# First MLP: the lowest score level from token rows, and levels two and three from one load of pair-scaled keys

### What is the reference?

```python
for t in range(S):
    kt, vt, rt = (k[:, :, t], v[:, :, t], r[:, :, t])
    cur = np.einsum('bhd,bhe->bhde', u[None] * kt, vt)
    y[:, :, t] = np.einsum('bhd,bhde->bhe', rt, state + cur)
    state = w[None, :, :, None] * state + np.einsum('bhd,bhe->bhde', kt, vt)
x = y.transpose(0, 2, 1, 3).reshape(B * S, H * D)
h = x @ w_in                                     # first MLP
x = (np.maximum(h, 0.0) + alpha * np.minimum(h, 0.0)) @ w_out
h = x @ w_in2                                    # second MLP
sp = np.where(h > 20.0, h, np.log1p(np.exp(np.minimum(h, 20.0))))
return (h * np.tanh(sp)) @ w_out2
```

### What was edited?

From chunk 5 on (`c >= by_token`), the scores of a unit are formed otherwise.

- Level 0 (a key and the query just behind it) leaves TensorE. The host also stores the queries shifted by one token (`following`); SyncE loads them into `near`, GpSimd multiplies them by the keys, VectorE sums each head's 48 products into `beside`, and two copies under the level-0 mask place them.
- All keys are scaled by their place in their pair (the scaling of level 1). One weight load of those keys meets three sets of queries, 96 columns: those of level 1, those of level 2 and a third set, the level-2 queries with two more steps of decay (`power[..., 2:6]`). In level 2 a block of four keys is two pairs: the pair next to the queries takes the level-2 set, the farther pair takes the third one, and a sixth mask (`widen_mask`) picks the latter.
- Levels 3, 4 and 5 stay as they were. `near` and `key_table` use the space of power tables that are free by then.

```diff
--- before.py
+++ after.py
...
         padded = result[:, 1:3, 0:2 * KT * HALF].rearrange("p e (q k n) -> p e q k n", q=2, k=KT)
-        k_size = 2 * (LEVELS - 1) * 2 * CHUNK
+        k_size = (LEVELS - 1) * 2 * CHUNK
         q_size = k_size // 2
-        sizes = (k_size, q_size, 4 * FEATURES, 4 * FEATURES, 6 * PAIRS * CHUNK, 4 * FEATURES)
+        sizes = (2 * (k_size + q_size), 4 * FEATURES, 4 * FEATURES, 6 * PAIRS * CHUNK, 4 * FEATURES)
         arena = sb("arena", [P, sum(sizes)])
         starts = [sum(sizes[:i]) for i in range(len(sizes) + 1)]
-        keys, queries, k_state, v_state, rk_rows, rk_tok = (arena[:, a:b] for a, b in zip(starts, starts[1:]))
-        keys_flat = keys
-        keys = keys.rearrange("p (x l n) -> p x l n", x=2, l=LEVELS - 1)
-        queries = queries.rearrange("p (x l n) -> p x l n", x=2, l=LEVELS - 1)
+        scaled, k_state, v_state, rk_rows, rk_tok = (arena[:, a:b] for a, b in zip(starts, starts[1:]))
+        scaled = scaled.rearrange("p (x n) -> p x n", x=2)
+        all_keys = scaled[:, :, 0:k_size]
+        keys = all_keys.rearrange("p x (l n) -> p x l n", l=LEVELS - 1)
+        key_slot = {1: 0, 3: 1, 4: 2, 5: 3, 2: 4}
+        queries = scaled[:, :, k_size - CHUNK:].rearrange("p x (l n) -> p x l n", l=LEVELS)
         k_state = k_state.rearrange("p (r e h d) -> p r e h d", r=2, e=2, h=H)
         v_state = v_state.rearrange("p (r e h d) -> p r e h d", r=2, e=2, h=H)
         rk_rows = rk_rows.rearrange("p (r v a t) -> p r v a t", r=2, v=3, a=PAIRS)
...
         power = sb("power", [P, 2, PAIRS, HALF])
         power_far = sb("power_far", [P, PAIRS, 2, HALF])
         power_rev = sb("power_rev", [P, PAIRS, CHUNK])
+        near = power_rev.rearrange("p a t -> p (a t)")[:, 0:FEATURES]
+        key_table = power[:, 1, :, 0:QUARTER]
         power_tok = sb("power_tok", [P, PAIRS, 2, D])
         bonus_tok = sb("bonus_tok", [P, FEATURES])
-        mask = sb("mask", [P, LOW, CHUNK // 2], I8)
+        mask = sb("mask", [P, LOW + 1, CHUNK // 2], I8)
         ident = sb("ident", [P, P])
         zero = sb("zero", [P, 1])
         w_pow = sb("w_pow", [P, LEVELS + 1, 2, PAIRS])
         neg_slope = sb("neg_slope", [P, STEPS])
         diag = sb("diag", [P, 2, H])
+        beside = sb("beside", [P, 2, H])
         u_rows = sb("u_rows", [P, PAIRS, 2])
         half = sb("half", [P, 1])
         shift = sb("shift", [P, 1])
...
             return banks.rearrange("p q (u n) -> p (q u) n", u=2)[:, :, l * QUARTER:(l + 1) * QUARTER]
+        def wide_scores(banks):
+
+            return banks.rearrange("p q (u n) -> p (q u) n", u=2)[:, :, 0:3 * QUARTER]
+
         third = KT * CHUNK
         per_chunk = 16 * 2
...
                 last = scale_query_level(engine, par, x, l, early)
             return last
+        def scale_wide_queries(engine, par, x):
+
+            pairs = slice(2 * x, 2 * x + 2)
+            src = rk_rows[0:ROWS, par, 0, pairs].rearrange("p a (i b m) -> p a i b m", b=2, m=4)[:, :, :, 1]
+            dst = queries[0:ROWS, x, 0].rearrange("p (a i m) -> p a i m", a=2, m=4)
+            return engine.tensor_tensor(dst, src, spread(power[0:ROWS, 0, pairs, 2:6], 2, CHUNK // 8), ALU.mult)
+
+        def scale_all_keys(engine, par, x):
+
+            pairs = slice(2 * x, 2 * x + 2)
+            src = rk_rows[0:ROWS, par, 1, pairs].rearrange("p a (i m) -> p a i m", m=2)
+            dst = keys[0:ROWS, x, key_slot[1]].rearrange("p (a i m) -> p a i m", a=2, m=2)
+            return engine.tensor_tensor(dst, src, spread(key_table[0:ROWS, pairs, QUARTER - 2:QUARTER], 2, CHUNK // 2),
+                                        ALU.mult)
+
         def scale_query_level(engine, par, x, l, early):
             pairs = slice(2 * x, 2 * x + 2)
             m = 1 << l
             src = rk_rows[0:ROWS, par, 0, pairs].rearrange("p a (i b m) -> p a i b m", b=2, m=m)[:, :, :, 1]
-            dst = queries[0:ROWS, x, l - 1].rearrange("p (a i m) -> p a i m", a=2, m=m)
+            dst = queries[0:ROWS, x, l].rearrange("p (a i m) -> p a i m", a=2, m=m)
             table = fwd_table if early else power[:, 0]
             return engine.tensor_tensor(dst, src, spread(table[0:ROWS, pairs, 0:m], 2, CHUNK // (2 * m)), ALU.mult)
...
             pairs = slice(2 * x, 2 * x + 2)
             m = 1 << l
             src = rk_rows[0:ROWS, par, 1, pairs].rearrange("p a (i b m) -> p a i b m", b=2, m=m)[:, :, :, 0]
-            dst = keys[0:ROWS, x, l - 1].rearrange("p (a i b m) -> p a i b m", a=2, b=2, m=m)[:, :, :, 0]
-            table = rev_table if early else power_rev[:, :, CHUNK - QUARTER:CHUNK]
+            dst = keys[0:ROWS, x, key_slot[l]].rearrange("p (a i b m) -> p a i b m", a=2, b=2, m=m)[:, :, :, 0]
+            table = rev_table if early else key_table
             return engine.tensor_tensor(dst, src, spread(table[0:ROWS, pairs, QUARTER - m:QUARTER], 2,
                                                          CHUNK // (2 * m)), ALU.mult)
...
                 reached(sp, kstate_done, 2 * (c - 1))
                 first = 0 if c >= by_token else 1
                 sp.dma_start(rk_tok[:, c % 2, first:2], rkv[c, :, first:2]).then_inc(rk_in[c % 2], 16)
+
+            def load_near(c):
+
+                reached(sp, s_beside, c - by_token)
+                sp.dma_start(near[:], rkv[c, :, 3]).then_inc(near_in, 16)
             def load_v(c):
...
                 load_v(c)
             for i in range(RAW, RAW + SPARE):
                 load_weights(i)
+            sp.wait_ge(key_table_in, 1)
+            sp.wait_ge(s_ptr, 1)
+            load_near(by_token)
             load_rk(CHUNKS_PER_TILE + 2)
+            load_near(by_token + 1)
             for i in range(RAW + SPARE, RAW + SPARE + 3):
                 load_weights(i)
...
                 fill_holes(sp, c - 2)
                 load_far(c)
                 load_v(c)
+                if c + 1 < CHUNKS:
+                    load_near(c + 1)
                 for i in behind:
                     load_weights(i)
             for c in range(CHUNKS - 2, CHUNKS):
...
                     nc.gpsimd.affine_select(out=v, in_=v, pattern=pattern, base=base, channel_multiplier=sign,
                                             compare_op=ALU.is_ge, fill=0.0).then_inc(s_masks, 1)
+            def widen_mask():
+
+                v = mask[:, LOW].rearrange("p (i m) -> p i m", m=4)
+                nc.gpsimd.affine_select(out=v, in_=v, pattern=[[-8, CHUNK // 8], [0, 4]], base=0, channel_multiplier=1,
+                                        compare_op=ALU.is_ge, fill=0.0).then_inc(wide_mask, 1)
+                pool.wait_ge(wide_mask, 1)
+                nc.gpsimd.affine_select(out=v, in_=v, pattern=[[8, CHUNK // 8], [0, 4]], base=1, channel_multiplier=-1,
+                                        compare_op=ALU.is_ge, fill=0.0).then_inc(wide_mask, 1)
+
             def keys_of(c, par, x):
                 reached(pool, score_done, 2 * c + x - 1)
                 if isinstance(c, int) and c == CHUNKS_PER_TILE + 1:
                     pool.wait_ge(key_done, 2 * c)
-                for l in range(1, LEVELS):
+                    pool.wait_ge(key_table_in, 1)
+                scale_all_keys(nc.gpsimd, par, x)
+                for l in range(3, LEVELS):
                     last = scale_key_level(nc.gpsimd, par, x, l, False)
                 last.then_inc(key_done, 1)
             def queries_of(c, par, x):
                 reached(pool, score_done, 2 * c + x - 1)
+                if not isinstance(c, int) or c >= by_token:
+                    scale_wide_queries(nc.gpsimd, par, x)
                 scale_queries(nc.gpsimd, par, x).then_inc(q_done[x], 1)
             def rows_for_state(c, par, uses, x):
...
                 pool.wait_ge(rk_in[par], 16 * uses)
                 reached(pool, s_diag, c)
+                pool.wait_ge(near_in, 16 * (c + 1 - by_token))
+                nc.gpsimd.tensor_tensor(near[:], near[:], rk_tok[:, par, 1], ALU.mult).then_inc(s_near, 1)
                 nc.gpsimd.tensor_tensor(ruk[:], rk_tok[:, par, 0], rk_tok[:, par, 1], ALU.mult).then_inc(s_rk, 1)
                 pool.wait_ge(s_rk, c + 1 - by_token)
                 if isinstance(c, int) and c == by_token:
...
             first_product_by_row()
             pool.wait_ge(s_table, 3 * LEVELS)
             first_tile()
+            widen_mask()
             chunk(5, 1, 3, own=(6,), theirs=((EARLY - 1,), (EARLY + 2,)))
             chunk(6, 0, 4, own=(10,), theirs=((7,), (9,)))
             chunk(7, 1, 4, own=(14,), theirs=((11,), (13,)))
...
             def pick_scores(v, rep):
+                c, x = divmod(v, PER_CHUNK)
                 dve.wait_ge(score_done, v + 1)
                 if v < FIRST:
                     dve.wait_ge(fill_done, v + 1)
...
                     dve.wait_ge(high_picked, picked_through(v))
                 dve.sem_clear(pick_done)
                 done = 0
-                for l in range(low_levels(rep)):
-                    m = 1 << l
```

(55 more changed lines are left out.)

### What does the profiler show before the change?

The page is one execution under the profiler, slowest core; times in us unless marked ns, Lnnn a source line. Parts: engine busy times, 40 slices in busy tenths (PEclk is TensorE's granted clock), DMA queues, the critical chain, the costliest instruction groups (busy, mean ns, idle before and its releaser), DMA issues.

```text
span 956.1 us, 24577 instructions
## 1 busy us (share of the span) xinstructions
PE 934.8 (98%) x9644; PEld 767.5 (80%) x9644; DVE 650.7 (68%) x1305; ACT 637.3 (67%) x1341; POOL 366.7 (38%) x643
## 2 busy tenths in 40 slices
PE   8888999999999999999999999999999999999998
PEld 5567888878888887888888888888888888888886
DVE  6877776766676666666643448877777777677776
ACT  8676666555555565455545668877787787787775
POOL 8887777666676667766503410000000000000000
PEclk9999999999999999999999999999999999999999
DMA  6344432221211222222032330100000000000000
GB/s 172 117 136 142 133 105 93 64 78 59 94 60 59 92 95 61 62 94 61 7 121 99 99 116 1 34 34 34 1 33 34 1 33 0 33 0 1 34 0 34
DMA packets 25997, 60.39 MB, mean 63 GB/s; under 512 B 5377, under 2 KB 11425, under 8 KB 25889
## 3 DMA queue, kind: packets, MB, share of 16 engines
q1 hardware_dynamic: 24016, 49.74, 16.6%
q10 hardware_dynamic: 1872, 9.18, 2.4%
HBM read 47.20 MB, written 9.44 MB: 59 GB/s over the span
## 4 chain that ended last, share of the span: by engine, by line
PE 82%; ACT 7%; DVE 7%; issue 3%; ACTq 0%; DVEq 0%
PE acc L1191 36%; PE hid L1175 25%; PE lev L1175 10%; DVE scores L680 5%; PE lev L1245 4%; DVE hid L775 2%; PE tok L1266 2%; ACT scores L979 2%; ACT scores L994 1%; PE lev L1218 1%; PE acc L1149 1%; ACT hid L1051 1%; PE hid L1245 1%; ACT arena L954 1%; ACT relu_neg L1050 1%
## 5 line engine op out<-in xcount | busy, mean ns | idle before, releaser
L1175 PE MATMUL hid<-x_parts,w_hi 128*128 128x512 f32 x864 | 289.6, 390 | 0.0
L1191 PE MATMUL acc<-g_hi,w_hi 128*128 128x512 f32 x573 | 227.4, 397 | 0.0
L1191 PE MATMUL acc<-g_hi,w_lo 128*128 128x512 f32 x573 | 223.6, 390 | 1.5 <-issue 1.5
L1175 PEld LDWEIGHTS hid<-x_parts,w_hi 128*128 128x128 f32 x864 | 162.2, 188 | 34.1 <-issue 0.3
L680 DVE COPY_PREDICATED scores<-mask,lev 64x128 f32<-64x128 int8 x430 | 153.4, 357 | 42.5 <-ACT scores L994 23.7
L1175 PE MATMUL hid<-x_parts,w_lo 128*128 128x512 f32 x432 | 168.1, 389 | 0.0
L1191 PE MATMUL acc<-g_lo,w_hi 128*128 128x512 f32 x573 | 161.2, 390 | 1.6 <-issue 1.6
L775 DVE SCALAR_TENSOR_TENSOR hid<-relu_neg,neg_slope,hid 128x512 f32<-128x512 f32 x96 | 72.5, 755 | 100.3 <-ACT hid L1051 99.1
L1050 ACT ACTIVATE relu_neg<-hid 128x512 f32<-128x512 f32 x96 | 57.1, 594 | 110.1 <-PE hid L1175 108.0
L1191 PEld LDWEIGHTS acc<-g_lo,w_hi 128*128 128x128 f32 x573 | 107.5, 188 | 26.5 <-issue 3.9
L1191 PEld LDWEIGHTS acc<-g_hi,w_hi 128*128 128x128 f32 x573 | 107.5, 188 | 22.7
(11 more groups left out here) (119 smaller groups left out, 1397.1 us busy)
## 6 DMA issues: line engine op xcount, KB each, us to landing
arena<-rk_t SPq DMA_DIRECT2D x24, 448.0 KB, 4.3
w_raw<-weights SPq DMA_DIRECT2D x26, 384.0 KB, 3.0
arena<-rkv SPq DMA_DIRECT2D x19, 384.0 KB, 3.5
arena<-far_t SPq DMA_DIRECT2D x24, 224.0 KB, 3.0
arena<-rkv SPq DMA_DIRECT2D x48, 96.0 KB, 2.6
x_dram<-result ACTq DMA_DIRECT2D x6, 768.0 KB, 3.9
arena<-x_dram SPq DMA_DIRECT2D x6, 768.0 KB, 4.4
out<-result ACTq DMA_DIRECT2D x5, 768.0 KB, 3.3
```

The lines of the kernel that those rows point to most:

```text
L1175: last = nc.tensor.matmul(to[:, 0:TILE], w[:, j, kt * P:(kt + 1) * P], x[:, par, kt], start=x is x_hi and w is w_hi and kt == 0, stop=x is ...
L1191: last = nc.tensor.matmul(acc[d][:, 0:TILE], w[:, j, cols], g[:, j % RING], start=j == 0 and g is g_hi and w is w_hi, stop=j == STEPS - 1 ...
```

### How long did it take before?

| what | value |
| --- | --- |
| time, median of 3 runs | 959.25 us (957.49 to 969.87) |
| profiled execution: time, span | 957.87 us, 956.1 us |
| TensorE matmul busy | 934.8 us (98% of the span) |
| VectorE / ScalarE / GpSimd busy | 650.7 / 637.3 / 366.7 us |
| granted clock of TensorE, mean | 1.00 |
| first MLP with attention between its steps | about 60 to 500 us |
| matmul busy share from 100 to 500 us | 98 to 100% in each 100 us |
| GpSimd busy from 100 to 200 us | 75.26 us |

### What was predicted before the run?

The prediction took TensorE to bound the kernel where the change acts. From 959.25 us it subtracted 8 us for the score block and added 2 us for the first MLP's start: about 953 us, 8 times in 10 between 945 and 961 us.

### Did it help?

The edit cost 3.9% of the run time.

The changed kernel is slower: 1009.79 us median of 10 executions (994.35 to 1014.1), beside 960.27 us (955.89 to 978.16) for the kernel before. Executions of either kernel fall into two groups, one with a lower TensorE clock; all ratios here leave that group out, save one execution of 1007.31 us: 1.0391, 95% interval 1.0318 to 1.0463, some 995 us against 958 us. The profiled execution took 995.15 us (span 993.4 us; before 956.1 us).

A forecast was written before the change was run, and what follows sets the result against it.

The forecast's parts named there:

- TensorE bounds the kernel, so what its score block sheds should reach the end.: First MLP, 100 to 500 us: TensorE matmuls busy 98 to 100%, so time cut from its score block shortens the kernel.
- The score block falls by 0.21 us, 8 us in all.: TensorE's score block per unit: from 1.32 us to 1.11 us, saving 0.21 us, in 38 units 8 us.
- Columns did not simply cost three times as much: Score block rival: quadrants overlap only two by two, 96 columns cost three times 32, nothing saved; with load delays about 964 us.
- the four quadrants that were assumed: Score block: all four array quadrants stream at once, 7.3 ns per 32-column instruction plus 6.5 ns weight load; 96 columns 28 ns.
- "About 2 us are left" for the picks: VectorE in each unit: picks end at 310.0, the attention needing them starts at 312.9, so added picks should be absorbed.
- its chance of 0.04 for a kernel over 2% slower: Whole kernel: chance 0.04 of slower by over 2%, beside 0.91 for within 2% and 0.05 for faster by over 2%.
- Two more picks at 0.38 us.: VectorE per unit, off the path: two more picks at 3.84 / 10 = 0.38 us each, besides half a reduction.
- 2 us for the start of the first MLP.: Start of the first MLP: VectorE and GpSimd also split weights there, so 2 us is charged.
- The prediction did suspect this queue: Load queue, part of the 964 us rival: the new load waits for VectorE's first sum and holds up weight loads behind it.
- GpSimd absorbs its new work.: GpSimd gets about 0.8 us more per unit on average, idles 2.57 us before its next rows, and should absorb it.

### Why was the prediction wrong?

The forecast was 953 us (945 to 961), a little under the kernel before; the changed kernel takes about 995 us, 3.9% more than before.

**The main cause.** In the first MLP the limit passed from TensorE to a ring through VectorE and ScalarE: VectorE's picks (the masked copies of a unit's scores into the score matrix), the next activation, the diagonal fill, the relus, another activation, the state copies, the next picks. The kernel before goes around it in 10.13 to 10.19 us where it catches up after a delay, and TensorE needs 10.66 us per unit. The change cuts TensorE to 10.36 us and lengthens the picks from 3.84 to 4.74 us, and with them the ring to 11.02 us. The ring then also no longer makes up for the 2 us of copy-out at the end of each tile of eight units: such a tile took 91.8 to 92.0 us instead of 85.7 to 86.6. These units lost 28.0 us; with 11.2 us at the start, and 1.9 us that come back behind them, the span grew by 37.3 us. Proof from either side: the kernel before with nothing added but two repeated picks per unit was 2.9% slower (ratio 1.0294, 984.2 us at best, ring 11.08 us), and the changed kernel with all new work but without its four new picks took 956.36 us, with TensorE 99 to 100% busy from 100 us on.

- *"TensorE bounds the kernel, so what its score block sheds should reach the end."* True of the kernel before, but with a margin of only half a microsecond per unit. The ring's parts stood in its trace: ten picks in 3.84 us, and the activation right behind them with no idle time in front.
- *The score block falls by 0.21 us, 8 us in all.* Right in kind: it fell from 1.32 to 1.04 us, 0.28 us, or 10.6 us over 38 units. Columns did not simply cost three times as much. If the 48 instructions that stayed kept their 13.75 ns, the 16 with 96 columns took about 24 ns each, where the warm-up products of the kernel before give 0.91 ns a column, 87 ns for 96: by this estimate more than three ran at a time, near the four quadrants that were assumed. The Trainium skill (TensorEngine Tiling (Array Packing), section Tiling Modes, Key Properties) says that different tiles execute weight loads and matmuls in parallel; the block's 1.04 us agrees.
- *"About 2 us are left" for the picks.* This is the step that failed. The slack was read from the end of the picks to the attention that needs them, as if VectorE were waiting for TensorE alone. But the picks also hold up the next activation, which holds up ScalarE, which holds up the next picks. The true slack was 10.66 - 10.15 = 0.5 us, and the picks grew by 0.9 us. No rival of the prediction named this ring; its chance of 0.04 for a kernel over 2% slower rested on other grounds.
- *Two more picks at 0.38 us.* The sum was near (0.77 us forecast, 0.9 us measured), its parts were not. The pair for the third query set costs 0.64 us: with the level-0 picks reading PSUM the ring measured 10.83 us, near 10.15 + 0.64. The rest is the level-0 pair, 620 ns a pick instead of 447, because it reads mask and sums both from SBUF while GpSimd works; that is 13.2 us of VectorE's time, and the changed kernel with these picks read from PSUM was 9 to 13 us faster (982.16 us at best, ratio 1.0272).
- *2 us for the start of the first MLP.* It was 11.2 us. The first load of shifted queries sat in the queue behind loads that wait for the attention of the first tile; GpSimd waited 10.45 us for it, with the rows that TensorE needed next behind that product in its list. With this load alone issued earlier the ratio to the kernel before fell from 1.0391 to 1.0267 (983.91 us at best). The prediction did suspect this queue, but the wrong way round, with the new load holding up others: the new load was the one held up.
- *GpSimd absorbs its new work.* Right for GpSimd itself: with all of it in place and the new picks gone the stage runs at TensorE's pace. What its products do cost is the delay of the level-0 picks on VectorE.

### What carries over to other kernels?

When one engine is busy 98%, find the next limit before cutting its work: look for stretches where the kernel catches up after a delay, because the period there (10.15 us here, beside 10.66) is that of the second limit. Engines that each work through a list in order and hand work back and forth form a ring; an instruction that seems to have 2 us until its result is used may have far less, 0.5 us here, before it delays the ring. A new load needs its place in an in-order queue checked against what the loads ahead of it wait for.

### What did the runs show of the hardware?

A predicated copy on VectorE with mask and data both in SBUF was delayed beside GpSimd's two-input products: 437 to 1582 ns, mean 620 ns over 76 copies, where the same copy with its data in PSUM took 436 to 464 ns, mean 447 ns. By the profile's spans, each of the 40 copies longer than 470 ns ended 0.30 to 0.32 us after the end of a GpSimd product that it overlapped, so they look held until that product ended rather than slowed beside it. A copy that began just before a product's end lost nothing: the one at 312.21 us, 0.07 us before an end, took 445 ns. One of the longest, 1.57 us at 184.92 us, began 0.24 us before a product and ended 0.30 us after that product's end. The Trainium skill (GPSIMD Engine Reference, section Specifications) names contention with VectorE instructions that have two SBUF inputs; these runs agree, and add its size for this instruction. Copies with only the mask in SBUF showed no such delay beside the same products (282 to 459 ns).

TensorE's granted clock was 1.00 until 66 us. It then stood idle for 8.95 us, and from 74 to 80 us it was granted 0.50, the lower of its two levels (1.2 GHz). The score block there, still 96 instructions of 32 columns, took 2.34 us, where the same block took 1.33 us in the kernel before; from 82 us on the clock was 1.00 again.
